# The first search and the first expert's stage of a routed two-layer kernel: splits moved from VectorE to GpSimd, and an order of its own

### Which function is being tuned?

```python
# 1: a gated linear recurrence over q, k, v gives x: 3072 tokens x 320
# 2: experts with a fixed capacity
logits = x @ w_gate                        # 8 experts
order = np.argsort(-logits.flatten())      # best pairs first
for idx in order:
    tok, e = idx // 8, idx % 8
    if assigned[tok] >= 0 or counts[e] >= 384: continue
    assigned[tok] = e; counts[e] += 1
for e in range(8):
    x[assigned == e] -> np.maximum(x @ w1[e], 0.0) @ w2[e]    # 320 -> 1024 -> 320
# 3: a gated product
out = (x @ w_a * (x @ w_b)) @ w_out        # 320 -> 1536 -> 320
```

### Which lines change?

Five things are changed. The low parts of w_out (`low_out`) and the last rows of w_a and w_b (`low_rest`) are subtracted on GpSimd during the first search, ahead of the first gather; w_out is loaded and its high parts are copied there too, and tensors change places so that it doesn't lie over the raw w_a and w_b. The start and the end of the search have fewer steps on VectorE. The third part of the first expert's weights is loaded only when the second gather has landed. The first tiles are turned as soon as they are gathered (the last third once it is widened), and the first `up` takes all products with the high part of x ahead of those with the low part. The first expert's stage has places of its own for the visits, and an order of its own on VectorE.

```diff
-SPLIT_EARLY = {1: 2, 2: 3}
-WO_EARLY = 4
+SPLIT_EARLY = {0: 2, 3: 3}
...
                 at_least(sp, sm["w_split"], k * Q + q - 1)
+                if isinstance(k, int) and k == 0 and q == 2:
+                    sp.wait_ge(gathered[T - 2], 16)
...
-        weights(0)
         for q in range(Q):
-            if q == 0:
-                sp.wait_ge(sm["t_done"], T)
             at_least(sp, sm["wo_split"], q - 1)
             sp.dma_start(wo_raw[q % 2], w_out[q * GQ * P:(q + 1) * GQ * P, :].rearrange("(g p) d -> p g d", p=P)
                          ).then_inc(wo_in[q % 2], 16)
+        weights(0)
...
+        def low_rest(i, z):
+            cols_ = slice(z * F2 // 2, (z + 1) * F2 // 2)
+            pool.wait_ge(sm["wab_hi"], i + 1)
+            pool.tensor_tensor(second[i][64:P, 2, cols_], wab_raw[64:P, i, 2, cols_], f32(second[i][64:P, 2, cols_]), ALU.subtract
+                               ).then_inc(sm["rest_lo"], 1)
+
+        def low_out(q):
+            pool.wait_ge(sm["wo_hi_done"], q + 1)
+            pool.tensor_tensor(wo_lo[:, q * GQ:(q + 1) * GQ, :], wo_raw[q % 2], f32(wo_hi[:, q * GQ:(q + 1) * GQ, :]), ALU.subtract
+                               ).then_inc(sm["wo_split"], 1)
+
+        for i in range(2):
+            for z in range(2):
+                low_rest(i, z)
+        pool.wait_ge(sm["rest_lo"], 4)
+        for q in range(Q):
+            low_out(q)
+        pool.wait_ge(sm["wo_split"], Q)
         gather(0)
-        pool.wait_ge(sm["wo_split"], Q)
...
-            pe.wait_ge(sm["xg_wide"], T * k + t + 1)
             if ps is psT:
+                pe.wait_ge(sm["xg_wide"], T * k + t + 1)
                 at_least(pe, sm["x1_ready"], T * k + t)
+            else:
+                pe.wait_ge(gathered[t], 16 * (k + 1))
             for j in range(3):
+                if j == 2 and ps is not psT:
+                    pe.wait_ge(sm["xg_wide"], T * k + t + 1)
...
-        pe.wait_ge(sm["x1_ready"], T)
-        up(0, 0)
-        up(0, 1)
+        def first_up():
+
+            c, ps = slice(0, P), psA[0][:, 0:CAP]
+            pe.wait_ge(sm["w_split"], 1)
+            pe.wait_ge(sm["x1_hi_ready"], T)
+            for j in range(2):
+                pe.matmul(ps, w1_hi[0][:, j, c], x1_hi[:, j, :], start=(j == 0), stop=False)
+                pe.matmul(ps, w1_lo[0][:, j, c], x1_hi[:, j, :], start=False, stop=False)
+            pe.matmul(ps, w1_hi[0][:, 2, c], x1_hi[:, 2, :], start=False, stop=False)
+            pe.wait_ge(sm["x1_ready"], T)
+            for j in range(3):
+                last = pe.matmul(ps, w1_hi[0][:, j, c], x1_lo[:, j, :], start=False, stop=(j == 2))
+            last.then_inc(sm["up_done"], 1)
+
+        first_up()
+        up(0, 1, {6: lambda: count(1, 0)})
...
+            if early:
+                up_at = {2: {6: b(0)}, 4: {2: c(1)}, 6: {0: c(2)}, 7: {2: c(3)}}
+                down_at = {1: {2: b(1)}, 3: {0: b(2)}, 4: {4: b(3)}}
+                ends_at = {10: c(4), 17: b(4)}
...
+        def propose_first():
+
+            highest(logit)
+            step(dve.tensor_tensor(weight[:, :, :], first[:, :, :], tb(tie8[:, :]), ALU.mult))
+            step(dve.tensor_reduce(wmax[:, :], weight[:, :, :], AX.X, ALU.max))
+            step(dve.tensor_tensor(ohc[:, :, :], weight[:, :, :], eb(wmax[:, :]), ALU.is_equal))
+            high_half()
+            step(dve.tensor_copy(key[0][:, :], halfi[:, 0, :]))
+            compare(0)
+
+        def low_half():
+
+            step(dve.tensor_scalar(halfi[:, 1, :], bits[:, :], 65535, None, ALU.bitwise_and))
+            step(dve.tensor_copy(half[:, 1, :], halfi[:, 1, :]))
+            step(dve.tensor_scalar(lo1[:, :], half[:, 1, :], UNIT, UNIT, ALU.mult, ALU.add))
...
-            if at_first:
-                step(dve.tensor_copy(given[:, :, :], prop[:, :, :]))
-            else:
+            if not at_first:
                 step(dve.tensor_tensor(given[:, :, :], given[:, :, :], prop[:, :, :], ALU.add))
-            step(dve.tensor_tensor(given[:, :, :], given[:, :, :], eb(sel[:, :]), ALU.mult))
-            step(dve.tensor_reduce(newtie[:, :], given[:, :, :].rearrange("p j e -> p e j"), AX.X, ALU.add))
-            dve.tensor_copy(mine[:, :], newtie[:, :]).then_inc(sm["given_ready"], 1)
+            step(dve.tensor_tensor(given[:, :, :], ohc[:, :, :] if at_first else given[:, :, :], eb(sel[:, :]), ALU.mult))
+            with nc.allow_low_precision(reason="whole numbers up to TILES = 24"):
+                dve.tensor_reduce(mine[:, :], given[:, :, :].rearrange("p j e -> p e j"), AX.X, ALU.add
+                                  ).then_inc(sm["given_ready"], 1)
...
         for r in range(ROUNDS):
             if r < 2 * Q:
                 low_second(r // Q, r % Q)
-            else:
-                low_rest(r // (2 * Q + 2), r % 2)
             is_full(r)
             narrow(0, r)
...
         low_parts(0, 0)
-        low_parts(0, 1)
-        low_rest(1, 1)
         leave_full()
         leave_out()
+        propose()
         low(0, 0, acc[0])
-        propose()
-        for t in range(1, T):
-            low(0, t, acc[t])
         weigh_rest()
+        low(0, 1, acc[1])
         propose_rest()
+        low(0, 2, acc[2])
         keys()
...
+        low_parts(0, 1)
         h_low(0, 0)
-        h_low(0, 1)
...
+            if early:
+                tally(p, 0)
+                low_parts(0, 2)
+                narrow(p, 0)
+                h_low(k, 1)
+                tally(p, 1)
+                h_low(k, 2)
+                low_parts(0, 3)
+                narrow(p, 1)
+                h_low(k, 3)
+                tally(p, 2)
+                h_low(k, 4)
+                narrow(p, 2)
...
```

More of the change, by code:

```diff
@@ L717, in experts @@
     wa, wb = second
+    w1_hi = [sb(f"w1_hi{n}", [P, 3, FQ * P], F32R) for n in range(Q)]
+    w1_lo = [sb(f"w1_lo{n}", [P, 2, FQ * P], F32R) for n in range(Q)]
+    w2_hi = [sb(f"w2_hi{n}", [P, FQ, DM + 64], F32R) for n in range(Q)]
+    w2_lo = [sb(f"w2_lo{n}", [P, FQ, 2 * P], F32R) for n in range(Q)]
     wo_hi = sb("wo_hi", [P, GT, DM], F32R)
@@ L724, in experts @@
     w2_raw = [sb(f"w2_raw{n}", [P, FQ, DM]) for n in range(2)]
[L725 to L729, removed]
     idx_g = sb("idx_g", [P, T], U32)
@@ L818, in experts @@
     wo_hi_done wo_split made counted spread given_ready given_sum v_step cmp_ready full_ready
-    wab_hi wab_lo member_ready ranked x2_mm x2_turned x2_folded out_mm slots_ready slots_mm expert_known grouped parts_ready""".split()
+    wab_hi wab_lo rest_lo member_ready ranked x2_mm x2_turned x2_folded out_mm slots_ready slots_mm expert_known grouped parts_ready""".split()
     sm = {n: sem(n) for n in names}
@@ L945, in pair_first @@
             if isinstance(k, int) and k == 0:
-                pe.wait_ge(sm["wab_lo"], 2 * Q + 4)
+                pe.wait_ge(sm["wab_lo"], 2 * Q)
+                pe.wait_ge(sm["rest_lo"], 4)
             c = slice(0, P)
@@ L1041, in _ @@
             turn_tile(0, t, acc[t])
-        pe.wait_ge(sm["x1_ready"], T)
-        up(0, 0)
-        up(0, 1)
+        def first_up():
[12 more added lines that the diff above has]
+        up(0, 1, {6: lambda: count(1, 0)})
         def turn(k, beside):
             p = k + 1
+            early = isinstance(k, int) and k == 0
             def c(r):
@@ L1057, in turn @@
             up_at, down_at, pair_at, project_at, ends_at = {}, {}, {}, {}, {}
-            if search:
+            if early:
+                up_at = {2: {6: b(0)}, 4: {2: c(1)}, 6: {0: c(2)}, 7: {2: c(3)}}
+                down_at = {1: {2: b(1)}, 3: {0: b(2)}, 4: {4: b(3)}}
+                ends_at = {10: c(4), 17: b(4)}
+                pair_at = {0: {6: c(5)}, 1: {0: b(5)}, 2: {8: c(7)}, 3: {8: c(8)}, 4: {6: c(9), 15: b(9)}, 5: {6: b(10)},
+                           6: {10: lambda: ranks(p)}, 7: {11: lambda: slots(p, 0)},
+                           8: {1: lambda: slots(p, 2), 9: lambda: slots(p, 3)}}
+                project_at = {0: {0: c(6), 8: b(6)}, 1: {0: b(7)}, 2: {0: b(8)}, 3: {8: c(10)}, 4: {8: lambda: total(p)},
+                              6: {4: lambda: slots(p, 1)}}
+            elif search:
                 up_at = {2: {4: c(0)}, 3: {4: b(0)}, 4: {6: b(1)}, 5: {0: c(2)}, 6: {2: c(3)}}
@@ L1066, in turn @@
                 pair_at = {6: {0: lambda: ranks(p)}}
-            if beside:
+            if beside and not early:
                 pair_at |= {7: {2: lambda: slots(p, 0), 11: lambda: slots(p, 1)}, 8: {4: lambda: slots(p, 3)}}
@@ L1080, in turn @@
                     pair(k, g + 1, pair_at.get(g + 1, {}))
-                    if beside and 8 <= g < 8 + T:
+                    if beside and 8 <= g < 8 + T and not (early and g < 7 + T):
                         turn_tile(k + 1, g - 8)
@@ L1088, in turn @@
                 project(k, g, project_at.get(g, {}))
+                if early and 8 <= g < 7 + T:
+                    turn_tile(k + 1, g - 8)
         turns(pe, turn)
@@ L1107, in high_out @@
```

(113 more changed lines are left out.)

### What did one profiled run look like?

One profiled execution on the slowest core, in us unless ns is written; L12 is line 12 of the kernel. 1 busy time (PEld: TensorE's weight loads), 2 busy tenths in 40 slices (PEclk: granted clock), 3 DMA queues, 4 the chain that ended last, 5 costly groups with the idle time before them and its releaser, 6 DMA issues.

```text
span 849.2 us, 16474 instructions
## 1 busy us (share of the span) xinstructions
PE 771.2 (91%) x5728; PEld 727.3 (86%) x5728; DVE 623.7 (73%) x1839; ACT 288.2 (34%) x522; POOL 150.8 (18%) x201
## 2 busy tenths in 40 slices
PE   0999999642899999999999999999999999999994
PEld 0999999531798989998998999899989999999994
DVE  7688888888788877797788778877877873463321
ACT  4344444402332522342234225322422342252221
POOL 6566666301000110011011001100110110011001
PEclk9999999855799999999999999999999999999998
DMA  3776678304202300230032004002300321030000
GB/s 110 238 226 210 213 214 256 102 0 135 72 24 80 105 24 2 69 92 23 0 113 70 0 18 142 24 0 68 91 24 0 93 86 45 29 92 24 1 1 24
DMA packets 51696, 66.63 MB, mean 78 GB/s; under 512 B 6448, under 2 KB 42304, under 8 KB 51648
## 3 DMA queue, kind: packets, MB, share of 16 engines
q1 hardware_dynamic: 37424, 50.31, 19.6%
q10 hardware_dynamic: 11856, 7.87, 3.1%
q0 software_dynamic: 2368, 7.88, 2.9%
HBM read 57.88 MB, written 8.16 MB: 78 GB/s over the span
## 4 chain that ended last, share of the span: by engine, by line
PE 53%; DVE 17%; DMA 4%; issue 2%; ACT 2%; SPq 1%; POOL 1%; DVEq 0%; ACTq 0%
PE acc L901 19%; PE psB L901 16%; PE psA L901 16%; DMA w_raw<-in_w_dram 4%; DVE ab L1456 2%; DVE w_lo L1375 2%; DVE ab_lo L1461 1%; DVE w_lo L1371 1%; DVE cmp L1200 1%; DVE at_slot L1351 1%; DVE w_hi L1373 1%; PE psT L993 1%; ACT a_sb L1174 1%; DVE x_lo L1401 1%; PE psT L1007 1%
## 5 line engine op out<-in xcount | busy, mean ns | idle before, releaser
L901 PE MATMUL psA<-x_hi,wa 128*128 128x384 f32 x480 | 133.9, 341 | 0.0
L901 PE MATMUL psB<-x_hi,wb 128*128 128x384 f32 x480 | 131.4, 337 | 0.0
L1456 DVE TENSOR_TENSOR ab<-a_sb,psB 128x384 f32<-128x384 f32 x96 | 52.9, 551 | 74.4 <-ACT a_sb L1174 67.7
L1174 ACT COPY a_sb<-psA 128x384 f32<-128x384 f32 x96 | 46.0, 479 | 174.4 <-PE psB L901 174.4
L869 POOL DMA_INDIRECT xg<-xs_dram,idx_g x24 | 26.1, 1087 | 438.4 <-DVE idx_g L1365 433.6
L901 PE MATMUL psB<-x_lo,wb 128*128 128x384 f32 x288 | 98.7, 343 | 0.0
L901 PE MATMUL psA<-x_lo,wa 128*128 128x384 f32 x288 | 97.3, 338 | 0.0
L901 PE MATMUL acc<-wo_hi,ab_hi 128*128 128x320 f32 x288 | 91.1, 316 | 1.0 <-DVE ab_lo L1461 1.0
L901 PE MATMUL acc<-wo_lo,ab_hi 128*128 128x320 f32 x288 | 90.4, 314 | 0.0
L901 PE MATMUL acc<-wo_hi,ab_lo 128*128 128x320 f32 x288 | 89.3, 310 | 0.0
L901 PEld LDWEIGHTS psB<-x_hi,wb 128*128 128x128 f32 x480 | 87.4, 188 | 0.0
(11 more groups left out here) (263 smaller groups left out, 1742.6 us busy)
## 6 DMA issues: line engine op xcount, KB each, us to landing
w_raw<-in_w_dram SPq DMA_DIRECT2D x32, 320.0 KB, 3.9
w_raw<-in_w_dram SPq DMA_DIRECT2D x32, 256.0 KB, 3.0
toks<-in_tok_dram SPq DMA_DIRECT2D x24, 324.0 KB, 3.3
qks<-in_qk_dram SPq DMA_DIRECT2D x48, 160.0 KB
w_raw<-in_w_dram SPq DMA_DIRECT2D x64, 64.0 KB, 3.2
gate<-in_tok_dram SPq DMA_DIRECT2D x6, 640.0 KB, 5.8
xs_dram<-y ACTq DMA_DIRECT2D x24, 160.0 KB, 3.3
qst<-in_qk_dram ACTq DMA_DIRECT2D x48, 60.0 KB
```

What stands on the lines that cost most here:

```text
L901: last = pe.matmul(ps, w, x, start=start, stop=stop)
L1174: act.copy(a_sb[g % 2][:, :], psA[g % 2][:, 0:CAP]).then_inc(sm["a_copied"], 1)
L1456: dve.tensor_tensor(ab[g % 2][:, :], a_sb[g % 2][:, :], psB[g % 2][:, 0:CAP], ALU.mult).then_inc(sm["ab_done"], 1)
```

### How fast was the old version?

| | us |
|---|---|
| median of 3 runs | 849.53 |
| profiled execution, its own time | 850.96 |
| its span in the profile | 849.2 |
| TensorE busy | 771.2 (91%) |
| VectorE busy | 623.7 (73%) |
| ScalarE busy | 288.2 (34%) |
| GpSimd busy | 150.8 (18%) |

### What was predicted before the run?

VectorE's first search and the gathers bound the kernel until 213.99 us, then TensorE. Savings of 3.2 us before the first product and 3.3 us in the stage gave 843.0 us, 839.0 to 848.0 in 8 of 10 cases.

### What happened to the run time?

Change in run time: +0.49%.

The changed kernel took 854.41 us (median of 6 runs, 853.47 to 855.66) against 850.45 us before (6 runs); the ratio is 1.0049, with a 95% interval of 1.0038 to 1.0060. It is slower by about 4 us, where 843.0 us was forecast.

What follows compares the result with a forecast made beforehand.

Steps and rivals of the forecast that it cites:

- steps saved in the first search (start, rounds, end): VectorE's first search: fewer steps at start 0.3 us, four subtractions moved to GpSimd 0.5, copy and short steps at end 0.9.
- gathers and the first product: Before TensorE's first product: third weight load held back and earlier turning 1.0 us; starting on high products before x_lo 0.5.
- first expert's stage: Inside the stage: tally first and w_out's splits off VectorE win 3.3 of 4.2 us lost to a wait and lower clock.
- eight subtractions on GpSimd, "off the path": During the first search: about 19 us on GpSimd, within the 37 us from 167 to 204 us, so no cost.
- The tail: GpSimd at half speed, VectorE slowed: gathers 3 us late, TensorE waits 4 us, loses its clock; 850.5 us; slower 0.05.

### Why was the prediction wrong?

The forecast was 843.0 us, about 6.5 us faster; the kernel took 854.41 us against 850.45 us, 4 us slower. The main cause: eight subtractions that the change put on GpSimd read SBUF while VectorE ran the first search, and VectorE's steps with two inputs in SBUF waited for the one beside them to end. The search grew from 40.63 to 50.30 us. With these subtractions cut to one column, and all else of the change in place, the search took 38.77 us and the kernel 842.40 us; with each replaced by three fills, which write but read nothing, the search took 38.77 and the kernel 842.98 us; with eight subtractions of these sizes added to the kernel before, and nothing else of the change, it took 861.98 us instead of 850.24.

| term of the forecast | forecast, us | measured, us |
|---|---|---|
| steps saved in the first search (start, rounds, end) | -1.7 | -1.86 (40.63 to 38.77, without the GpSimd reads) |
| gathers and the first product | -1.5 | -1.94 (10.20 to 8.26) |
| first expert's stage | -3.3 | -3.87 (84.72 to 80.85) |
| eight subtractions on GpSimd, "off the path" | 0 | +11.53 (38.77 to 50.30) |

**The step that failed** is the one on GpSimd. The forecast took the duration of a GpSimd step in the recurrence (0.88 us for 328 elements), scaled it to 19 us for the eight subtractions, and found that 19 us fit into the 37 us of the search. The 19 us came out, as the subtractions were busy for 18.9 us, but partly by luck: one of 960 elements, 2.58 us by the scaling, took 2.26 us where nothing held it up, and up to 2.99 us beside VectorE's steps. And "it fits into a gap of its own engine" is an answer about GpSimd alone. What they did to VectorE was not asked, although VectorE was the engine on the path, with steps that read two tensors from SBUF in every round.

**The profile before had the answer**, beside the very line that was read for GpSimd's speed. These are lines of the timeline of the kernel before, in the recurrence, at 153 and at 158 us:

```profile
153.69 0.73 POOL L297 TENSOR_TENSOR st_old<-state,dec 120x328 f32<-120x328 f32 x1
153.79 0.65 DVE L619 SCALAR_TENSOR_TENSOR den<-num,denh 128x8 f32<-128x8 f32 x1
...
158.74 0.16 POOL L308 IOTA ints<- 128x16 int32 x1
158.80 0.17 DVE L619 SCALAR_TENSOR_TENSOR den<-num,denh 128x8 f32<-128x8 f32 x1
```

The same VectorE step of eight elements takes 0.65 us beside a GpSimd multiplication, and ends when that ends (154.44 and 154.42 us); beside an `IOTA`, which reads nothing, it takes 0.17 us. Over the 24 times that it runs in the kernel before, its median is 0.654 and its minimum 0.166 us. That fourfold difference at one shape is a wait inside the instruction. Such a wait is booked as busy time and is in no list of waits: for VectorE from 165 to 192 us of the changed kernel that list names only TensorE (1.4 us) and ScalarE (0.2 us), not GpSimd.

The Trainium skill has the rule on the page "SBUF — State Buffer", section "Who interferes with whom": a VectorE instruction with two SBUF inputs contends with a GpSimd instruction that reads SBUF, not with one that only writes it. The Trainium skill says in the section "Summary: rules for kernel authors" of that page that whichever of the two issues second is blocked until the first has ended. The runs agree on both halves: in the changed kernel the w_a subtractions took 2.57 to 3.02 us beside subtractions on GpSimd, and with fills in their place, which kept GpSimd busy for 19.6 us, 0.95 us.

**The tail was named, but too small.** The strongest way to the other side was GpSimd at half speed with VectorE slowed beside it, 3 us late at the gathers, and a new wait of TensorE of 4 us in the stage: 850.5 us. VectorE was slowed, but GpSimd's subtractions took no longer in all than forecast, no new wait of TensorE in the stage was longer than about 0.5 us, and the delay was 11.5 us. VectorE's share of it had no price from a row; the 0.48 us by which the eight-element step above is stretched, beside one GpSimd step of 0.73 us, was a row to start from.

**What was right**: all three gains came, each a little larger than forecast. TensorE's wait of 2.65 us for the first gather of counts is gone, and with it the drop of the granted clock behind it, where products had taken 0.52 instead of 0.34 us: over the stage the granted clock was 0.97 of full speed, against 0.95 before. These lines of the changed kernel's timeline show that gather without a wait, and a product behind it at 0.34 us:

```profile
228.98 0.23 PE L1028 MATMUL psT<-part_at,ones 128*128 128x120 bf16 x1
...
229.28 0.34 PE L921 MATMUL psA<-x_lo,w_hi 128*128 128x384 f32 x1
```

The three gains are worth 7.8 us of the kernel (850.24 to 842.40 us) where GpSimd's subtractions are cut to one column. What a kernel would take that keeps them and makes the low parts on an engine that doesn't block VectorE was not measured.

### What carries over to other kernels?

Before work is moved to GpSimd because GpSimd is idle, look at what VectorE does in the same stretch: VectorE's steps with two inputs in SBUF and GpSimd's subtractions ran one after the other, so together they took about the sum of their times, and where VectorE is on the path, the part of GpSimd's time that meets such steps is added to the end. Fills beside such steps cost nothing here, and the step with its large operand in PSUM went through. That doesn't make fills free beside every VectorE step, as the casts below show. Compare the minimum and the median of one instruction at one shape in the profile before: a step that is sometimes four times as long may be waiting inside, and what ends together with it tells for what.

### What did the runs show of the hardware?

The block works in both directions. With the subtractions cut to one column, GpSimd's tiny step is stretched by VectorE, as these lines of that kernel's timeline show:

```profile
178.89 0.96 POOL L881 TENSOR_TENSOR wo_lo<-xg,wo_hi 128x1 fp32r<-128x1 f32 x1 [3.62 <-ACT wo_hi L1157]
...
178.85 0.95 DVE L1448 TENSOR_TENSOR wb<-wab_raw,wb 128x768 fp32r<-128x768 f32 x1
```

A step of one column, which took 0.19 us where VectorE had no such step, took 0.96 us, and ended at 179.85 us, 0.05 us after VectorE's. And of 18.9 us of GpSimd's subtractions, 11.5 us came back as delay of the search: VectorE reads two tensors from SBUF for a large part of each round (0.62 us of compare and 0.95 us of subtraction in 2.2 us), so most of GpSimd's time met it.

Two inputs are not the whole of it. In the timeline of the kernel before, VectorE's steps with one input in SBUF are stretched too:

```profile
152.85 0.88 POOL L282 TENSOR_TENSOR state<-st_old,work 120x328 f32<-120x328 f32 x1 [1.26 <-DVE work L609]
153.29 0.47 DVE L617 TENSOR_SCALAR denh<-num 128x8 f32<-128x8 f32 x1
...
158.59 0.17 DVE L617 TENSOR_SCALAR denh<-num 128x8 f32<-128x8 f32 x1
...
160.44 0.62 DVE L631 CAST rown<-ints 128x24 f32<-128x24 int32 x1
160.53 0.54 DVE L632 CAST tilev<-ints 128x24 f32<-128x24 int32 x1
160.87 0.15 POOL L322 MEMSET round_at<- 128x15 f32 x2
```

The step of 153.29 ends at 153.76 us, 0.03 us after GpSimd's addition; beside an `IOTA` it takes 0.17 us. The two casts end at 161.06 and 161.07 us, just behind the last of a row of GpSimd fills, at 161.02; in the changed kernel, where the fills end 0.25 us after the first cast began, that cast takes 0.28 us. So these fills, which read nothing, seem to have held up casts. That is read from the ends alone: no run changed it, and no step with one input from SBUF ran beside the subtractions or fills of the search.
